# Attention with routing inside: one ring of score buffers, log1p as a series, a third Q and K slot, router steps at chosen tiles

### Which function is being tuned?

```python
# attention: 4 batches, 8 heads, 576 rows, head size 64
scores = scale * q @ k.T
scores = where(scores >= max(scores, -1) - tau, scores, -1e9)
attn = exp(scores - max(scores, -1)); attn /= attn.sum(-1) + 1e-9
x = (attn @ v) rearranged to 2304 tokens x 512
# router: 8 experts, the best two of each token
noise_scale = np.log1p(np.exp(x @ w_noise))
noisy = x @ w_gate + noise_scale * noise
top2 = two largest of noisy; top2_w = softmax over the two
x = sum over the two of top2_w * (relu(x @ w1[e]) @ w2[e])
# dense layer: 512 -> 2048 -> 512
h = x @ w_in
out = where(h > 0, h, exp(min(h, 0)) - 1) @ w_out
```

### What does the change do?

- Score buffers: the three pairs of banks are taken in turn over all tiles of all batches. Before, the turn began anew in each batch; 40 is one more than a multiple of 3, so two tiles per boundary used a pair two tiles after its last use, and TensorE made their scores behind the transposes.
- log1p: the ScalarE logarithm is replaced by a series on VectorE, 2 s + ... in s = e / (e + 2).
- Router steps: 15 instead of 13, no longer one in each tile but at the tiles of STEPS_AT (tiles 0, 1 and 2 of a head).
- The inversion of the row sums goes from a head's last tile to tile 1 of the next head.
- Q and K have three slots instead of two; GpSimd may begin a head when the one three back is done.
- The scatters of a batch come later in GpSimd's queue, most of them behind a split.
- ScalarE's loop over the inner batches is unrolled.

```diff
+    HEADS_IN = 3
-        q_pair = sb("q_pair", [P, 2, NT * P], F32R, a)
+        q_pair = sb("q_pair", [P, HEADS_IN, NT * P], F32R, a)
...
-        def slot(t):
-            if t == TILES - 1:
-                return (t - 2) % 3
-            return t % 3 if t < TILES else (t - TILES) % 3
+        def slot(at):
+            return at % 3
-        def used_by(t):
-            return t - 3 if t not in (TILES - 1, TILES + 1) else t - 2
...
-        RANK_AT = G_DONE + 10
+        RANK_AT = G_DONE + 12
         ROUTE_AT = G_DONE - 1
+        LOG1P = [2.000000007877749, 0.6666631593507906, 0.4002485372356232, 0.2796141883332212, 0.28174657270344106]
...
             def split_head(b, h, route=False):
-                n, s = b * H + h, h % 2
-                if h > 0:
-                    pool.wait_ge(sm["qk_done"], CREDIT + b * TILES + NT * (h - 1))
+                n = b * H + h
+                s = n % HEADS_IN
+                if n >= HEADS_IN:
+                    pool.wait_ge(sm["qk_done"], CREDIT + NT * (n - HEADS_IN + 1))
...
-                if route and h == H:
-                    scatter(x_rows[(b - 1) % 2], 3, 5)
                 if b > 1 and h == 1:
-                    scatter(x_rows[b % 2], 5, 7)
+                    scatter(x_rows[b % 2], 3, 5)
+                if b > 1 and h == 2:
+                    scatter(x_rows[b % 2], 7, 2 * NT)
...
                 if b > 1 and h == 1:
-                    scatter(x_rows[b % 2], 7, 2 * NT)
-                if route and h == H - 1:
+                    scatter(x_rows[b % 2], 5, 7)
+                if route and h == H:
                     pool.wait_ge(sm["idx_ready"], CREDIT + b)
                     carry_wait(pool, b - 1)
                     scatter(x_rows[(b - 1) % 2], 0, 3)
...
-            def router_logs(r):
+            def router_exp(r):
                 act.wait_ge(sm["z_neg"], CREDIT + r + 1)
                 nc.scalar.activation(r1[:, :, :], r0[:, :, :], ACT.Exp).then_inc(sm["z_exp"], 1)
-                act.wait_ge(sm["z_exp"], CREDIT + r + 1)
-                nc.scalar.activation(r0[:, :, :], r1[:, :, :], ACT.Ln, bias=1.0).then_inc(sm["z_ln"], 1)
...
-            with act.Fori(1, NB - 1) as b:
-                batch(b, True, True)
-            batch(NB - 1, True, False)
+            for b in range(1, NB):
+                batch(b, True, b < NB - 1)
...
-            STEPS, RANK_STEP = 13, 10
+            STEPS, RANK_STEP = 15, 12
+            STEPS_AT = {0: [0], 1: [1], 2: [2], 5: [3, 4], 6: [5, 6], 7: [7, 8], 10: [9, 10], 11: [11], 12: [12, 13], 15: [14]}
...
                 if step == 1:
-                    dve.wait_ge(sm["z_ln"], CREDIT + r + 1)
+                    dve.wait_ge(sm["z_exp"], CREDIT + r + 1)
+                    link(nc.vector.tensor_scalar(r2[:, :, :], r1[:, :, :], 2.0, None, ALU.add))
+                    link(nc.vector.reciprocal(r2[:, :, :], r2[:, :, :]))
+                    link(nc.vector.tensor_tensor(r0[:, :, :], r1[:, :, :], r2[:, :, :], ALU.mult))
+                    link(nc.vector.tensor_tensor(r2[:, :, :], r0[:, :, :], r0[:, :, :], ALU.mult))
+                if step == 2:
+                    link(nc.vector.tensor_scalar(r1[:, :, :], r2[:, :, :], LOG1P[4], None, ALU.mult))
+                    for i in (3, 2, 1):
+                        link(nc.vector.scalar_tensor_tensor(out=r1[:, :, :], in0=r1[:, :, :], scalar=LOG1P[i],
+                                                            in1=r2[:, :, :], op0=ALU.add, op1=ALU.mult))
+                if step == 3:
+                    link(nc.vector.scalar_tensor_tensor(out=r1[:, :, :], in0=r1[:, :, :], scalar=LOG1P[0],
+                                                        in1=r0[:, :, :], op0=ALU.add, op1=ALU.mult))
...
-                    if h > 1 or route:
+                    if b * H + h > 1:
                         dve.wait_ge(sm["o_done"], CREDIT + 3 * (b * H + h - 1))
...
-                    if t % NT == NT - 1:
-                        invert(t // NT)
-                    if route and 0 <= t - ROUTE_AT < STEPS:
-                        router_step(b - 1, t - ROUTE_AT)
+                    if t % NT == 1 and (t > NT or route):
+                        invert(t // NT - 1)
+                    if route and t >= ROUTE_AT:
+                        for step in STEPS_AT.get(t - ROUTE_AT, []):
+                            router_step(b - 1, step)
...
-                    s = h % 2
+                    s = (b * H + h) % HEADS_IN
...
-                    if used_by(t) >= 0 or route:
-                        pe.wait_ge(sm["mask_done"], CREDIT + b * TILES + used_by(t) + 1)
+                    if t > 2 or route:
+                        pe.wait_ge(sm["mask_done"], CREDIT + b * TILES + t - 2)
...
-                    if ahead and used_by(t + 2) < t:
+                    if ahead:
                         scores(t + 2)
                     if t > 1 or route:
                         times_v(t - 2)
...
                     transpose(t)
-                    if ahead and used_by(t + 2) == t:
-                        scores(t + 2)
```

### Where does the old version spend its time?

How to read it: one execution, slowest core, us unless ns; L and a number is a source line. 1 busy time by engine, 2 the same in 40 slices (tenths; PEclk the granted TensorE clock), 3 DMA queues, 4 the chain that set the end, 5 groups by cost and what they waited for, 6 DMA issues and landing times.

```text
span 1399.4 us, 25462 instructions
## 1 busy us (share of the span) xinstructions
PE 1298.6 (93%) x7816; PEld 1091.0 (78%) x7817; DVE 955.5 (68%) x2208; ACT 495.2 (35%) x960; POOL 419.2 (30%) x368
## 2 busy tenths in 40 slices
PE   6999999999981999999999999993999999999999
PEld 5878778778760787878778778882789998989897
DVE  6877787787854788988888889893653434344432
ACT  4666766766751112121211212111132222323222
POOL 5443354464332504152341533502701010101000
PEclk9999999999995899999999999996999999999999
DMA  5543455355423527656476565714402020202000
GB/s 173 151 142 113 121 186 158 103 183 156 119 74 136 161 73 238 198 186 193 147 245 194 165 210 168 233 56 138 157 21 67 0 67 0 67 0 67 4 20 23
DMA packets 86972, 171.94 MB, mean 123 GB/s; under 512 B 11264, under 2 KB 38656, under 8 KB 86912
## 3 DMA queue, kind: packets, MB, share of 16 engines
q0 software_dynamic: 25792, 79.70, 17.8%
q1 hardware_dynamic: 27856, 66.26, 15.2%
q10 hardware_dynamic: 33264, 25.18, 6.1%
HBM read 143.54 MB, written 27.53 MB: 122 GB/s over the span
## 4 chain that ended last, share of the span: by engine, by line
PE 77%; DVE 9%; DMA 6%; issue 3%; POOL 2%; ACT 2%; ACTq 1%; DVEq 0%; POOLq 0%; SPq 0%
PE ps L1077 6%; PE ps L1092 5%; PE ps L1220 5%; PE ps L1165 4%; PE ps L1218 4%; PE ps L1202 4%; PE ps L1219 4%; PE ps L1203 4%; PE ps L1204 4%; PE ps L1154 4%; PE ps L1156 4%; PE ps L1167 4%; PE ps L1155 4%; PE ps L1166 4%; DMA xb<-x_routed 4%; DVE ps L909 3%
## 5 line engine op out<-in xcount | busy, mean ns | idle before, releaser
L909 DVE STREAM_TRANSPOSE ps<-ps 32x256 f32<-32x256 f32 x688 | 319.8, 465 | 19.0 <-PE ps L1156 8.4
L378 POOL TENSOR_TENSOR w_lo<-w_raw,w_hi 128x1024 fp32r<-128x1024 f32 x80 | 191.8, 2405 | 188.0 <-DMA w_hi<-chunks 122.0
L763 DVE TENSOR_REDUCE row_max<-ps 128x1 f32<-128x576 f32 x160 | 120.6, 754 | 72.9 <-PE ps L1069 70.6
L1154 PE MATMUL ps<-w_hi,xb_hi 128*128 x344 | 138.6, 403 | 27.4 <-DVE xb_lo L902 27.4
L1165 PE MATMUL ps<-w_hi,ht_hi 128*128 x344 | 138.4, 402 | 10.2 <-DVE ht_lo L918 10.2
L971 DVE TENSOR_SCALAR g_raw<-ex 128x384 f32<-128x384 f32 x96 | 43.6, 454 | 149.3 <-ACT ex L632 149.3
L517 ACT ACTIVATE e_sb<-ps,stat,exp_scale 128x576 f32<-128x576 f32 x160 | 134.2, 839 | 22.7 <-DVE stat L774 22.6
L1156 PE MATMUL ps<-w_hi,xb_lo 128*128 x344 | 138.0, 401 | 0.0
L1167 PE MATMUL ps<-w_hi,ht_lo 128*128 x344 | 137.5, 400 | 0.0
L1155 PE MATMUL ps<-w_lo,xb_hi 128*128 x344 | 137.0, 398 | 0.0
L1166 PE MATMUL ps<-w_lo,ht_hi 128*128 x344 | 136.2, 396 | 0.0
(11 more groups left out here) (179 smaller groups left out, 2421.1 us busy)
## 6 DMA issues: line engine op xcount, KB each, us to landing
w_raw<-chunks SPq DMA_DIRECT2D x80, 512.0 KB, 3.6
w_hi<-chunks POOLq DMA_DIRECT2D x16, 2048.0 KB, 12.7
xb<-x_routed ACTq DMA_DIRECT2D x180, 64.0 KB, 2.5
y_routed<-y_sb ACTq DMA_DIRECT2D x43, 256.0 KB, 2.5
k_raw<-k SPq DMA_DIRECT2D x32, 288.0 KB, 3.1
q_pair<-q POOLq DMA_DIRECT2D x32, 288.0 KB, 3.7
k_hi<-k POOLq DMA_DIRECT2D x32, 288.0 KB, 4.5
w_hi<-chunks POOLq DMA_DIRECT2D x16, 512.0 KB, 6.1
```

The lines of the kernel that those rows point to most:

```text
L378: nc.gpsimd.tensor_tensor(w_lo[:, col], w_raw[:, s, :], w_hi[:, col].bitcast(F32), ALU.subtract).then_inc(sm["chunk_lo"], 1)
L909: tr = nc.vector.transpose(ht[32 * c:32 * c + 32, :, rows], h_banks(par)[rows].rearrange("p n (k c i) -> p (n k) c i", c=4, i=32)[:, :, c, :])
L1154: pe.matmul(h_banks(par)[:, n, :], xb_hi[:, k, :], w_hi[:, at], start=(k == 0), stop=False)
```

### What were the times without the change?

| what | value |
| --- | --- |
| median of 3 runs | 1404.91 us (1402.5 to 1406.84) |
| the profiled execution: time, span | 1401.33 us, 1399.4 us |
| busy over the span: PE, DVE, ACT, POOL | 1298.6, 955.5, 495.2, 419.2 us (93, 68, 35, 30%) |
| stretch 110 to 209 us: PE, DVE, ACT, POOL busy | 94.06, 77.70, 66.98, 42.65 us of 99.00 |
| stretch 209 to 309 us: the same | 95.84, 78.23, 68.99, 47.94 us of 100.00 |
| granted clock of TensorE in 12 to 110, 110 to 209, 209 to 309, 309 to 408 us | 1.00, 0.98, 0.98, 0.98 |
| first and last score multiplication (L1068) starts | 12.3 and 406.4 us |
| TensorE (L1068) waits for the split (L408) | 12.3 us in one wait |
| GpSimd waits for the load of K (L406), for the scores (L394) | 115.6 us in 32 waits, 81.3 us in 22 |

### Faster or slower?

Run time went down by 1.4%.

The changed kernel takes 1381.81 us (median of 4 runs, 1380.11 to 1387.92) against 1403.7 us of the kernel before in the same session: a ratio of 0.986, with a 95% interval of 0.9835 to 0.9885. It is faster by some 20 us. The time is 1.2 us under the lower end of the range that was given; 0.986 of the 1404.91 us that the prediction started from would be 1385 us.

The account below looks back on a forecast made before the run. It took TensorE, 93% busy, as the nearest limit in the four batches' attention, with only its waits to win. 11 (logarithm) + 4.5 (ring) + 1 (inversion) - 3 (steps) gave about 13 us less: 1392 us, range 1383 to 1403.

Parts of the forecast that it names:

- The logarithm: Router in three batches: ScalarE's two table loads make TensorE wait; removing them wins 3.5 us per batch, 10 to 11 us.
- Table load against series at the end: Last router, running alone at the end: the table load and the series that replaces it come out even.
- The ring: Score buffers at three batch boundaries: two scores each no longer wait for a mask; 1.5 us each, 4 to 5 us.
- The third slot and the moved scatters: Q and K slots and GpSimd's scatters: counted as zero, since TensorE waits for no split after its start.
- Inverting later: Inversion of the row sums moved later: saves perhaps 1 us.
- a charge of a third to a half of the series: VectorE's series and other steps, placed in tiles without a normalization, are charged only partly: 3 us in all.
- The strongest way to the other side: VectorE's linked steps delay maximum and mask, longer router holds TensorE: all eaten, 1409 us; slower by over 0.3%: 0.08.

### Why was the prediction right in direction and too small?

Forecast were 13 us less, measured some 20 (ratio 0.986; 1381.81 against 1403.7 us). The mechanisms that it named hold; a third, which it set to zero, was missed.

The main cause, in numbers: two stalls of TensorE in the tile loop are gone. ScalarE's table loads for the logarithm cost 8.1 us when they were put back into the changed kernel (1389.92 us; 6.6 by the ratios to the kernel before), and the old turn of the score buffers cost 7.3 us (1389.14; 6 by the ratios). That makes some 13 to 15 of the 20 us, each with an uncertainty of about 4 us; in the traces it is 6.4 us for the buffers, from first to last mask, and 6.1 us for the logarithm, in the two heads of each batch where its loads or its series stand. The rest, some 5 to 7 us, lies in the heads with router steps: in the kernel before, VectorE's short router operations and inversions fell on GpSimd's subtractions there and took 8.1 us over their shortest in batches 1 to 3, against 2.8 in the changed kernel. That this gave the rest is read from traces, not run by itself. The kernel before speaks for it: its tiles 29 and 30 of a batch took 6.86 and 6.80 us together where 2.0 and 2.2 us were lost so in them, and 5.92 where it was 1.0. The moved scatters were not undone by themselves, and router steps and inversion only together.

- The logarithm, forecast as 10 to 11 us won and 3 us given back for the series: right. With the logarithm back on ScalarE the heads with the loads took 13.4, 14.9 and 14.9 us where a head without router takes 11.2, so the stall is 9.5 us in sum; the series gives some 3 of these back. That it is ScalarE's lateness and not VectorE's wait showed when the logarithm's consumer was put four tiles later: 1390.34 us, no better. The Trainium skill, page "ScalarE: Activation LUTs", section "What ACT_TABLE_LOAD costs", has the table load as an instruction of ScalarE's own of about 1283 ns, and some 2.66 us for a whole switch with a drain. The trace agrees on the load, 1.28 us for each; of a drain it shows nothing, since ScalarE's next function starts 0.01 us behind the loads in the tile loop and the one before ends 0.02 us ahead of them.
- Table load against series at the end, forecast as even: the series is 0.7 us longer there. From the router's gate copy to the addition behind the logarithm it took 2.33 us (423.65 to 425.98) and takes 3.05 (404.67 to 407.72).
- The ring, forecast as 4 to 5 us: right mechanism, sized too small. I read one long step per boundary and took 1.5 us. The trace has two, tile 37 to 38 with 4.26 us and tile 39 to 40 with 3.51, and one more at the end of the last batch: three times 2.16 us less 0.3 that come back, and 0.94, are 6.5 us.
- "The third slot and the moved scatters I count as zero: after its start TensorE waits for no split." This step failed. It looked for TensorE waiting for GpSimd's results. GpSimd's subtractions reach TensorE by another way: VectorE's short operations that start during a subtraction last until it ends, and the next maximum and mask come late. With two slots in the changed kernel the time was 1391.23 us, though TensorE still waited for no split after the start; what such operations took over their shortest rose from 8.2 to 23.2 us, and the first normalization of a batch waited for the scatters. How these share the 9 us is open: without the inversion's addition, which took most of the 23.2, the kernel with two slots still took 1389.6 us.
- "Inverting later saves perhaps 1 us", and the steps' places as a charge of a third to a half of the series: this step failed too. With steps and inversion at their old places and all else changed the kernel took 1397.7 us, 15.9 more, and was no longer clearly faster than the one before (ratio 0.9959 to 1.0003). About half of that was the inversion's addition, which fell on GpSimd's subtractions and took up to 3.2 us instead of 0.17: left out at these places, the time was 1388.93 us, where the changed kernel without it took 1381.38. The parts therefore do not add up: undone one at a time they cost 7, 8, 16 and 9 us, twice the gain, because places, slots and series each decide what GpSimd's subtractions fall on.
- The strongest way to the other side, VectorE's linked steps delaying mask for mask, did not come: tiles with four series operations take 3.3 to 3.7 and 2.65 us, the two after them 1.66, and a head with series steps takes 11.4 to 12.3 us against 11.2 without.

### What carries over to other kernels?

Before short VectorE operations are moved or added, look at where GpSimd works on SBUF at that moment: an operation of 0.17 us can last as long as what GpSimd is doing. A function that needs another ScalarE table inside a loop costs two loads and what waits behind them, and a few small VectorE operations in tiles with room are the better price. In a ring of buffers, count whether the turn fits the number of rounds; where it does not, the loop pays at each seam, not only once.

### What did the runs show of the hardware that I had not expected?

VectorE's addition of a constant, copy, and operations with two operands in SBUF are held while GpSimd subtracts in SBUF, and end 0.02 to 0.06 us after it, in all 94 cases of the ten traces where one lasted over 0.25 us longer than its shortest: 0.17 us became 1.20, 1.12, 3.06 and 3.38 us, the last two over two subtractions in a row; a two-operand step of 0.20 us became 1.34. The inversion's reciprocal was held in none of the ten traced kernels (0.18 to 0.19 us, 32 in each), though in the three where it stands alone it began 27 times during a subtraction. Nor were the operations that read PSUM: row maximum and mask of the changed kernel ran beside GpSimd over 50 times each at their usual 0.72 to 0.76 and 0.80 to 0.82 us. The Trainium skill, page "SBUF — State Buffer", section "Who interferes with whom", says that the port pair that VectorE and GpSimd share is an exclusive lock, taken by copies and tensor_scalar in their two-port modes and by VectorE's second SBUF operand. The traces agree, with the numbers just given. Beyond that they show that VectorE may have to wait for two GpSimd instructions in a row (3.06 and 3.38 us), and at other times (1.20 us) comes after one. It was the same each time: of the operations that began in a subtraction with another right behind it, all 29 on K's, with Q's behind it, came after the first, and all 8 on Q's, with that of the expert weights behind it, had to wait for both. Why stays open.

A stall of VectorE can cost nothing. In the changed kernel an addition of 1.71 us in tile 36 of batch 0 made that tile 3.54 us long instead of 2.55, and the two after it took 1.73 and 1.89 us instead of 2.17 and 2.42: VectorE caught up. The stall of 3.38 us was too long for that, and cost 3.1. Where VectorE also has router steps there was less room: in tiles 29 and 30 of the kernel before, about 1 us more of such stalls made the two tiles 0.9 us longer.
